# Three of the 24 weight splits of a head pair move from ScalarE and VectorE to ScalarE and GpSimd

## The diff under test

For steps 0, 6 and 8 of each pair ScalarE copies the transposed weights unrounded to one buffer, `staged`, and GpSimd makes the high and the low part from it. VectorE skips its subtraction in these steps. GpSimd's new job for step 0 is the first of its round, and those for steps 6 and 8 come after the first widening. The bank of step 8 is free once ScalarE has copied it; those of steps 0 and 6 still wait for VectorE's scaling of the earlier pair's outputs, where it is there. ScalarE's copy into the buffer waits until GpSimd is done with the one before.

```diff
--- before.py
+++ after.py
@@ -126,6 +126,7 @@
         vn = [sb(a_only, f"vn{h}", [P, ST, D]) for h in range(2)]
         o_main = sb(a_only, "o_main", [P, 2, HALF])
         o_cross = sb(a_only, "o_cross", [P, 2, HALF])
+        staged = sb(a_only, "staged", [P, HALF])
         proj_split = sb(a_only, "proj_split", [P, 2, 2, P], F32R)
         proj_in = sb(a_only, "proj_in", [P, NB])
         proj_part = sb(a_only, "proj_part", [P, 2, NB], F32R)
@@ -216,6 +217,9 @@
         t_ready = sem("t_ready")
         pt_hi = sem("pt_hi")
         pt_lo = sem("pt_lo")
+        stage_ready = sem("stage_ready")
+        stage_hi = sem("stage_hi")
+        stage_done = sem("stage_done")
         av_done = sem("av_done")
         ot_copied = sem("ot_copied")
         den_done = sem("den_done")
@@ -331,6 +335,16 @@
         def ring_bank(*use):
             return RING[USES.index(use) % len(RING)]
 
+        POOL_STEPS = (0, 6, 8)
+
+        def split_count(p, m):
+
+            return (NS - len(POOL_STEPS)) * p + m + 1 - sum(q <= m for q in POOL_STEPS)
+
+        def stage_count(p, m):
+
+            return len(POOL_STEPS) * p + POOL_STEPS.index(m) + 1
+
         def parts_of_x(pair, c, t):
 
             return 1 + 6 * pair + 3 * c + t + 1
@@ -339,7 +353,11 @@
 
             if kind == "weights" and i in INVERSE_AT and not first:
                 return x_parts, parts_of_x(p - 1, *INVERSE_AT[i])
-            return {"weights": (pt_lo, NS * p + i + 1), "prep": (prep_lo, 4 * (p + 1) + i + 1),
+            if kind == "weights" and i in POOL_STEPS:
+                return stage_ready, stage_count(p, i)
+            if kind == "weights":
+                return pt_lo, split_count(p, i)
+            return {"prep": (prep_lo, 4 * (p + 1) + i + 1),
                     "bits": (bits_done, 2 * (p + 1) + i + 1), "bucket": (bucket_done, 3 * p + i + 1)}[kind]
 
         def bank_free(p, use, first=False, last=False, end=False):
@@ -594,6 +612,14 @@
                 pool.wait_ge(ot_copied, 4 * p + 3 + c)
                 nc.gpsimd.tensor_tensor(o_main[:, c], o_main[:, c], o_cross[:, c], ALU.add).then_inc(x_summed, 1)
 
+            def split_weights(p, m):
+
+                pool.wait_ge(stage_ready, stage_count(p, m))
+                wait(pool, av_done, NS * p + m - 3)
+                high(probT_hi[:, m % 4, :], staged[:]).then_inc(stage_hi, 1)
+                pool.wait_ge(stage_hi, stage_count(p, m))
+                sub(probT_lo[:, m % 4, :], staged[:], probT_hi[:, m % 4, :]).then_inc(stage_done, 1)
+
             def mix_block_0(d):
 
                 if d == 0:
@@ -615,6 +641,7 @@
 
             def step(p, first=False, last=False):
                 n = base + 3 * p
+                split_weights(p, 0)
                 if last:
                     pool.wait_ge(v_done[0], PAIRS)
                     mix_block_0(0)
@@ -630,6 +657,8 @@
                     denominator(0, 0)
                     denominator(0, 1)
                 widen(p, 0)
+                split_weights(p, 6)
+                split_weights(p, 8)
                 denominator(p, 2)
                 if last:
                     mix_block_0(3)
@@ -800,7 +829,10 @@
 
                 u, kt = m // 6, m % 6
                 h = u // 2 % 2
-                pe.wait_ge(pt_lo, NS * p + m + 1)
+                if m in POOL_STEPS:
+                    pe.wait_ge(stage_done, stage_count(p, m))
+                else:
+                    pe.wait_ge(pt_lo, split_count(p, m))
                 if kt == 0:
                     wait(pe, ot_copied, 4 * p + u)
                     if u % 2 == 0:
@@ -881,7 +913,7 @@
                 last.then_inc(tail_ready, 1)
 
 
-            pe.wait_ge(pt_lo, NS * PAIRS)
+            pe.wait_ge(pt_lo, split_count(PAIRS, -1))
             pe.wait_ge(ot_copied, 4 * PAIRS - 1)
 
             def g_product(j):
@@ -1061,6 +1093,10 @@
 
             def weights_high(p, m):
                 act.wait_ge(t_ready, NS * p + m + 1)
+                if m in POOL_STEPS:
+                    wait(act, stage_done, len(POOL_STEPS) * p + POOL_STEPS.index(m))
+                    to(staged[:], bank(ring_bank("weights", m), HALF)).then_inc(stage_ready, 1)
+                    return
                 wait(act, av_done, NS * p + m - 3)
                 to(probT_hi[:, m % 4, :], bank(ring_bank("weights", m), HALF)).then_inc(pt_hi, 1)
 
@@ -1292,7 +1328,7 @@
                 nc.vector.tensor_reduce(row_min[:, slot:slot + 1], score[n % 2], AX_X, ALU.min).then_inc(min_done, 1)
 
             def weights_low(p, m):
-                dve.wait_ge(pt_hi, NS * p + m + 1)
+                dve.wait_ge(pt_hi, split_count(p, m))
                 minus(probT_lo[:, m % 4, :], bank(ring_bank("weights", m), HALF),
                       probT_hi[:, m % 4, :]).then_inc(pt_lo, 1)
 
@@ -1378,9 +1414,12 @@
                     u, kt = m // 6, m % 6
                     n = 3 * u + SCORES_AHEAD + kt // 2
                     more = kt % 2 == 1 and not (end and n >= 0)
-                    weights_low(p, m)
+                    if m not in POOL_STEPS:
+                        weights_low(p, m)
                     if m in INVERSE_AT and not first:
                         c, t = INVERSE_AT[m]
+                        if m in POOL_STEPS:
+                            dve.wait_ge(stage_ready, stage_count(p, m))
                         scale_x(p - 1, c, t, t + 1, bank(ring_bank("weights", m))[:, HALF:HALF + P])
                     use = EXTRA.get(m)
                     if use and has(use, first, last):
```

## The computation

```python
mask = q_bucket[:, :, :, None] == k_bucket[:, :, None, :]
scores = scale * np.matmul(q, k.transpose(0, 1, 3, 2))
scores = np.where(mask, scores, -1000000000.0)
scores = scores - np.max(scores, axis=-1, keepdims=True)
attn = np.exp(scores)
attn = attn / (np.sum(attn, axis=-1, keepdims=True) + 1e-09)
return np.matmul(attn, v)
```

## Baseline

| | before |
|---|---|
| median of three runs | 731.44 us (729.91 to 731.61) |
| profiled execution | 730.18 us |
| its span in the profile | 728.0 us |
| TensorE busy in the span | 706.8 us (97%) |
| VectorE busy | 395.8 us (54%) |
| ScalarE busy | 330.4 us (45%) |
| GpSimd busy | 187.5 us (26%) |
| VectorE busy, 60 to 100 us | 36.74 of 40.00 us |
| TensorE busy, 60 to 100 us | 38.10 of 40.00 us |
| GpSimd busy, 60 to 100 us | 18.43 of 40.00 us |

### One profiled run, no edit

One profiled execution on the slowest core, in us unless ns is written; L12 is line 12 of the kernel. 1 busy time (PEld: TensorE's weight loads), 2 busy tenths in 40 slices (PEclk: granted clock), 3 DMA queues, 4 the chain that ended last, 5 costly groups with the idle time before them and its releaser, 6 DMA issues.

```text
span 728.0 us, 12466 instructions
## 1 busy us (share of the span) xinstructions
PE 706.8 (97%) x3908; PEld 632.3 (87%) x3908; DVE 395.8 (54%) x741; ACT 330.4 (45%) x695; POOL 187.5 (26%) x231
## 2 busy tenths in 40 slices
PE   7899999999999989999999999999999999999998
PEld 6688888888888879888888888888989998899987
DVE  5899898999989876563645744222311131112112
ACT  4787877879787963442333544131111111111110
POOL 2534463626446682000000354152000000000000
PEclk9999999999999999999999999999999999999999
DMA  8666858566674310000010042120300020001001
GB/s 180 149 157 142 192 124 205 122 157 156 139 178 103 85 27 6 1 0 7 0 63 1 1 150 80 66 87 30 131 1 0 1 87 0 0 0 44 1 0 44
DMA packets 59519, 53.09 MB, mean 73 GB/s; under 512 B 33888, under 2 KB 48736, under 8 KB 58528
## 3 DMA queue, kind: packets, MB, share of 16 engines
q1 hardware_dynamic: 57920, 52.29, 28.5%
q10 hardware_dynamic: 1568, 0.39, 0.3%
HBM read 23.57 MB, written 3.15 MB: 37 GB/s over the span
## 4 chain that ended last, share of the span: by engine, by line
PE 81%; DMA 6%; DVE 5%; issue 2%; ACT 2%; POOL 1%; SPq 1%; DVEq 0%; ACTq 0%; POOLq 0%
PE psum L693 74%; DMA chunks<-chunks 5%; PE psum L709 5%; DVE row_min L1292 2%; DVE chunks L1248 2%; SPq L363 1%; ACT chunks L1046 1%; PE psum L920 1%; DVE chunks L1256 1%; DVE xT L1313 1%; DMA proj_in<-in_proj_dram 1%; ACT o_main L1046 1%; PE psum L785 1%; ACT chunks L1059 0%; POOL chunks L517 0%
## 5 line engine op out<-in xcount | busy, mean ns | idle before, releaser
L693 PE MATMUL psum<-chunks 128*128 128x512 f32 (+2 forms) x1200 | 254.0, 359 | 2.2 <-ACT x L1084 1.5
L693 PEld LDWEIGHTS psum<-chunks 128*128 128x128 f32 x1200 | 210.7, 188 | 26.6 <-ACT x L1084 2.0
L1504 DVE SCALAR_TENSOR_TENSOR al<-psum,ah 128x384 fp32r<-128x384 f32 x64 | 35.7, 558 | 201.0 <-ACT ah L1226 201.0
L693 PE MATMUL psum<-uTh,chunks 128*128 128x384 f32 x512 | 141.6, 339 | 0.0
L1248 DVE TENSOR_TENSOR chunks<-psum,chunks 128x384 fp32r<-128x384 f32 x242 | 129.2, 548 | 14.4 <-ACT chunks L1046 12.7
L1226 ACT ACTIVATE ah<-psum 128x384 fp32r<-128x384 f32 x64 | 31.5, 492 | 221.1 <-PE psum L693 221.1
L693 PE MATMUL psum<-chunks,ah 128*128 128x512 f32 x384 | 121.9, 399 | 0.0
L517 POOL TENSOR_TENSOR chunks<-raw,chunks 128x512 f32 (+4 forms) x48 | 67.9, 1440 | 180.4 <-ACT chunks L1046 179.1
L693 PE MATMUL psum<-chunks,v_split 128*128 128x384 f32 x384 | 110.4, 369 | 2.5 <-ACT o_main L1046 0.9
L709 PE MATMUL psum<-ident,x 128*128 128x128 f32 x660 | 106.1, 274 | 5.5 <-DVE chunks L1248 4.7
L1046 ACT CAST chunks<-psum 128x384 fp32r<-128x384 f32 x192 | 91.9, 483 | 35.2 <-PE psum L709 20.1
(11 more groups left out here) (86 smaller groups left out, 576.3 us busy)
## 6 DMA issues: line engine op xcount, KB each, us to landing
chunks<-chunks SPq DMA_DIRECT2D x15, 576.0 KB, 4.8
raw<-in_moe_w_ch_dram SPq DMA_DIRECT2D x32, 256.0 KB, 2.8
chunks<-chunks SPq DMA_DIRECT2D x15, 384.0 KB, 6.5
vn<-in_v_dram SPq DMA_DIRECT2D x16, 192.0 KB, 3.9
out_dram<-res SPq DMA_DIRECT2D x12, 256.0 KB, 2.1
chunks<-chunks SPq DMA_DIRECT2D x15, 192.0 KB, 6.5
x<-in_q_dram SPq DMA_DIRECT2D x14, 192.0 KB, 2.9
chunks<-in_bucket SPq DMA_DIRECT2D x14, 192.0 KB, 3.8
```

The source lines that it names most:

```text
L693: return nc.tensor.matmul(dst, a, b, start=start, stop=stop)
L1504: nc.vector.scalar_tensor_tensor(out=al[:, f % 2, :], in0=bank(f % 2, HALF), scalar=0.0, in1=ah[:, f % 2, :].bitcast(F32), op0=ALU.max, op ...
```

## Expected

TensorE, busy 38 to 39 of every 40 us, was taken to bound attention, except steps 6 to 9, where VectorE is behind. Sum: 731.4 - 4.8 + 4.1 + 7.5 = 738.2, with restarts 739 us, range 733 to 744.

## Measured

The kernel now needs 1.1% more time.

The changed kernel took 738.83 us (738.35 to 738.98) beside 730.89 us before: a ratio of 1.0108, 95% interval 1.0095 to 1.0120.

What follows compares the result with a forecast made beforehand.

Steps and rivals of the forecast that it cites:

- The middle pairs gain what VectorE's subtraction cost in steps 6 to 9: Six middle pairs: without VectorE's three subtractions of about 0.55 us, each gains about 0.8 us, -4.8 us in all.
- The first pair loses 4.1 us: First pair: GpSimd waits for step 0's copy, denominators move from 27.7 to about 34.2; TensorE stops about 4.1 us.
- The last pair loses about 7.5 us: Last pair: step 6's split ends near 260.5, its products were taken at 253.81 before; about 7.5 us lost.
- step 8's split: Last pair: GpSimd's split of step 8, behind that of step 6, counted into the loss of about 7.5 us.
- Something for TensorE's restarts: Whole kernel: an addition for TensorE's restarts that takes the sum from 738.2 to 739 us.
- The strongest way to the other side: Both ends find unseen slack, every pair gains 0.8 us, time 725 us; chance of any faster result 0.07.

## Review

### Why the prediction was right

The main cause: GpSimd works through a fixed order, and in the first and the last pair of heads the new splits push work behind them that others wait for. With the first and the last pair split as before, and the change in the six middle pairs only, the kernel took 725.33 us, 0.7% less than before; with the change everywhere it took 738.83 us, 1.1% more. That the order does it was tested with all splits left on GpSimd: with the order altered at the two ends alone, the kernel took 731.08 us, no different from before; the first pair's loss went whole, and 4.4 of the last pair's 9.7 us. The loss was forecast at the two places where it was found: 739 us was predicted.

- *The middle pairs gain what VectorE's subtraction cost in steps 6 to 9, 4.8 us in six pairs.* Right: 184.25 us in place of 188.75, so 4.5 us or 0.75 us a pair, and the wait of 0.73 us of the bucket product for its bank, 4.3 us in six pairs, is gone. GpSimd's 0.83 and 1.01 us are longer than VectorE's 0.55 us, but nobody waits for them: the products come three steps later. The Trainium skill (GPSIMD Engine Reference, section 3, "Performance versus the Vector engine") measures an addition of two inputs as about twice as slow on GpSimd; here a subtraction took 1.01 us on GpSimd and 0.55 us on VectorE, which read one input from PSUM: 1.8 times.
- *The first pair loses 4.1 us, because the block weights now stand behind a split that waits for step 0.* Right in place and mechanism: the denominators came at 34.22 us (34.2 was forecast), VectorE waited 4.15 us, and the transposes of step 6 began at 35.12 in place of 31.24 us. The size was right as far as single executions tell: up to the second pair the loss was 3.45 us, and 3.20, 4.85 and 5.18 us in the three other builds with the same first pair. With the block weights split after the denominators the stretch takes 52.73 us, less than the 53.29 before: order alone made this loss.
- *The last pair loses about 7.5 us, because two mixes, a sum, a third mix and V stand ahead of the split of step 6.* Right in place and mechanism. The products of step 6 began at 260.34 us; in the kernel before they followed step 0 of the pair by 11.77 us, which from its start at 240.99 us would have been 252.76, so they were 7.6 us late. One detail was off. The forecast counted step 8's split into the loss, and no product waited for that; but ScalarE, held back by the one buffer, had its copy of the outputs still to do when the split of step 6 was ready, and with a second buffer the products began 1.0 us sooner. With the last pair put back alone the kernel took 730.10 us.
- *Something for TensorE's restarts, 0.8 us in the sum.* Too small for the last pair: after 5.9 us without work the clock was granted at 0.50, and with the wait filled by idle transposes it stayed at 1.00 and the last pair fell from 40.02 to 38.06 us. That term was 2.0 us, and with the 7.6 us of lateness it makes up nearly all of the last pair's 9.7 us. That the sum still came out at 739 us is partly luck. The last pair cost 1.4 us more than forecast, restarts counted there, and the middle gained 0.3 us less; against that stand 0.65 us less in the first pair and a starting time of 730.18 us in the execution compared, where the sum began at 731.4.
- *The strongest way to the other side, both ends with slack not seen, 725 us.* It did not happen, but 725.33 us is what the kernel takes once the ends are left as they were.

Two other explanations fell. The single staging buffer held ScalarE for 6.3 us, but with a second buffer TensorE still waited 4.87 us for GpSimd, the last pair gained 1.28 us, and the time was 738.37 us. And the loss is not all a matter of order: with the splits of steps 6 and 8 moved ahead of the third mix the last pair still took 35.63 us, 5.3 more than before, with GpSimd busy 21.2 of 24 us in it. Before the change GpSimd was already busy 24.77 of the last pair's 30.30 us, and three splits of 0.83 + 1.01 us bring that to 30.29. So GpSimd's load is the likely reason for what is left there; the clock, which fell to 0.50 in that kernel too, has a share that was not measured apart.

### What to carry to other kernels

When work moves to an engine with a small share of busy time, read its program order in the first and the last turn of the loop, not only in a middle one: an operation that waits for a late input holds back everything behind it, and the ends cost here more (13.2 us) than six middle turns gained (4.5 us). Read the share of busy time turn by turn as well: GpSimd's 26% of the span was 82% of the last pair. Move the work only in the turns where the engine has the time; here only the counts of the semaphores had to follow. And a long wait of TensorE can have a second price in the granted clock after it, here 2.0 us behind a wait of 5.9 us, which is read from the stretches behind the wait.

### What was not expected

The same short wait left TensorE's clock at either level. In the changed kernel TensorE waited 1.54 us up to 23.43 us, and the granted clock was 0.50 from 24 to 26 us; it then waited 2.63 us in the first pair at 1.00. In the kernel whose wait in the last pair was filled with idle transposes it waited 1.51 us up to 23.23 us and kept 1.00, but after the wait of 3.87 us that ended at 34.56 the clock was 0.50 until 40. With a second staging buffer it kept 1.00 over a wait of 1.60 us in the first place, so the length of that wait alone does not tell. The first was the cheaper place: 56.74 us up to the second pair, and 58.47 with the fall behind the wait. The likely reason, not tested, is that TensorE was slow there while GpSimd set the pace anyway. So one stretch can differ by 1.7 us between executions with the same work in it, half of the first pair's loss. It needs no other build: of 14 executions of the kernel before, the six with a mean granted clock of 1.000 took 729.66 to 730.38 us, and the eight at 0.995 to 0.998 took 730.98 to 733.09; 13 later ones divide the same way but for one of 732.69 us at 1.000. The Trainium skill (TensorE: Matmul & The Clock Gate, Part 1) says that idleness takes the array to 1.2 GHz and that sustained work brings it back to 2.4; the waits of 3.87 and 5.90 us here agree. Why it fell once around a wait of only 1.54 us stays open.
